# Inducing-point attention and two feed-forward networks on one core: the rows of x requested ahead of three weights

## The edit

The requests for w_out and w_in2 move from between the rows of x to behind the last of them, and w_in, which stood behind the last rows, now stands between the two.

```diff
             for i in range(1, NC):
                 if i == NC - 1:
                     sp.dma_start(x_nat[0:TB_LAST, NF * J:, :], x_last).then_inc(x_in[i], 16)
                 else:
                     sp.dma_start(x_nat[:, i * XT * J:(i + 1) * XT * J, :].rearrange("p (t j) c -> p t (j c)", j=J),
                                  x_tok[:, i * XT:(i + 1) * XT, :]).then_inc(x_in[i], 16)
-                if i == 4:
-                    sp.dma_start(wo1[:], w_out.rearrange("(p b) c -> p b c", b=FB)).then_inc(wo1_in, 16)
-                if i == 7:
-                    sp.dma_start(w2_raw[:], w_in2).then_inc(wi2_in, 16)
+            sp.dma_start(wo1[:], w_out.rearrange("(p b) c -> p b c", b=FB)).then_inc(wo1_in, 16)
             sp.dma_start(wi1[:], w_in).then_inc(wi1_in, 16)
+            sp.dma_start(w2_raw[:], w_in2).then_inc(wi2_in, 16)
```

## What the kernel has to compute

```python
def mab(q, kv):                              # scale = 1 / sqrt(C)
    s = scale * (q @ kv.T);  s = s - s.max(-1)
    a = exp(s);  a /= a.sum(-1) + 1e-9
    return a @ kv

h = mab(inducing, x)                         # x: 12480 x 128, inducing: 32 x 128
y = mab(x, h)                                # 12480 x 128
g = y @ w_in                                 # w_in, w_in2: 128 x 2048
y1 = (max(g, 0) + alpha * min(g, 0)) @ w_out # w_out, w_out2: 2048 x 128
u = y1 @ w_in2
out = (u * cos(u)) @ w_out2                  # 12480 x 128
```

## The kernel as it stood

| | |
|---|---|
| median of 3 runs | 1016.04 us (1015.64 to 1016.75) |
| the profiled execution's own time | 1019.73 us |
| its span in the profile | 1018.0 us |
| PE busy over the span | 989.0 us (97%) |
| DVE, ACT, POOL busy | 812.0, 804.1, 518.9 us |
| chain of work that ended last | PE 91%, DVE 3%, DMA 1% |
| transposes of the tenth chunk begin, and of the eleventh | 33.99 and 36.55 us |
| DVE L759 and L773 in that stretch, one operation | 0.16 and 0.21 us |

### Its profile

The page is one execution under the profiler, slowest core; times in us unless marked ns, Lnnn a source line. Parts: engine busy times, 40 slices in busy tenths (PEclk is TensorE's granted clock), DMA queues, the critical chain, the costliest instruction groups (busy, mean ns, idle before and its releaser), DMA issues.

```text
span 1018.0 us, 14259 instructions
## 1 busy us (share of the span) xinstructions
PE 989.0 (97%) x4709; PEld 792.0 (78%) x4709; DVE 812.0 (80%) x821; ACT 804.1 (79%) x926; POOL 518.9 (51%) x264
## 2 busy tenths in 40 slices
PE   6889999999999999999999999999999999999996
PEld 4447778888888888888888888888888888888875
DVE  6766988888788888888888888888878888888775
ACT  3645888888888888888888888888878888888885
POOL 4202445555645555555555555555555555555564
PEclk9989999999999999999999999999999999999998
DMA  9100000000000000000000000000000000000000
GB/s 343 39 39 1 0 11 1 11 12 1 11 10 0 10 10 0 10 10 0 10 10 0 10 10 0 10 10 0 10 10 0 10 10 6 6 11 8 4 11 15
DMA packets 55804, 17.37 MB, mean 17 GB/s; under 512 B 51968, under 2 KB 52192, under 8 KB 55264
## 3 DMA queue, kind: packets, MB, share of 16 engines
q1 hardware_dynamic: 55584, 16.98, 6.9%
q10 hardware_dynamic: 192, 0.02, 0.0%
HBM read 10.61 MB, written 6.39 MB: 17 GB/s over the span
## 4 chain that ended last, share of the span: by engine, by line
PE 91%; DVE 3%; issue 2%; ACT 2%; POOL 1%; DMA 1%; SPq 0%; DVEq 0%; ACTq 0%; POOLq 0%
PE y_ps L367 17%; PE y_ps L369 17%; PE y_ps L368 17%; PE u_ps L367 8%; PE u_ps L369 8%; PE u_ps L368 8%; PE t_ps L549 8%; PE y_ps L468 1%; PE t_ps L384 1%; POOL gate_lo L1022 1%; PE y_ps L414 1%; DMA x_nat<-in_x 1%; ACT gate_hi L716 1%; PE u_ps L395 1%; PE y_ps L574 1%
## 5 line engine op out<-in xcount | busy, mean ns | idle before, releaser
L1022 POOL TENSOR_TENSOR gate_lo<-gate,gate_hi 128x1024 fp32r<-128x1024 f32 (+1 forms) x199 | 469.7, 2360 | 419.2 <-ACT gate_hi L716 419.2
L696 ACT ACTIVATE turns<-u_ps 128x1024 int32<-128x1024 f32 (+1 forms) x198 | 200.2, 1011 | 152.4 <-PE u_ps L369 152.3
L897 DVE SCALAR_TENSOR_TENSOR angle<-turns,u_ps 128x1024 f32<-128x1024 int32 (+1 forms) x198 | 237.7, 1200 | 82.7 <-ACT turns L696 80.4
L950 DVE SCALAR_TENSOR_TENSOR gate<-u_ps,angle 128x1024 f32<-128x1024 f32 (+1 forms) x197 | 237.6, 1206 | 75.7 <-ACT angle L690 75.5
L917 DVE SCALAR_TENSOR_TENSOR relu_lo<-t_ps,relu_hi 128x1024 fp32r<-128x1024 f32 (+1 forms) x196 | 233.1, 1189 | 4.4 <-ACT relu_hi L702 4.3
L716 ACT ACTIVATE gate_hi<-gate 128x1024 fp32r<-128x1024 f32 (+1 forms) x199 | 206.9, 1040 | 1.7 <-DVE gate L950 1.2
L690 ACT ACTIVATE angle<-angle 128x1024 f32<-128x1024 f32 (+1 forms) x200 | 207.4, 1037 | 1.0 <-DVE angle L897 0.7
L702 ACT ACTIVATE relu_hi<-t_ps 128x1024 fp32r<-128x1024 f32 (+1 forms) x196 | 195.9, 1000 | 5.7 <-PE t_ps L549 5.7
L367 PE MATMUL y_ps<-gate_hi,wo_hi 128*128 128x512 f32 (+1 forms) x398 | 156.5, 393 | 5.7 <-POOL gate_lo L1022 5.3
L367 PE MATMUL u_ps<-y_hi,wi_hi 128*128 128x512 f32 (+1 forms) x396 | 156.4, 395 | 1.0 <-DVE gate L950 1.0
L367 PE MATMUL y_ps<-relu_hi,wo_hi 128*128 128x512 f32 (+1 forms) x402 | 156.7, 390 | 0.1
(11 more groups left out here) (129 smaller groups left out, 851.5 us busy)
## 6 DMA issues: line engine op xcount, KB each, us to landing
out<-out_stage SPq DMA_DIRECT2D x96, 64.0 KB, 2.2
x_nat<-in_x SPq DMA_DIRECT2D x11, 512.0 KB, 11.8
wo<-in_moe_w_out SPq DMA_DIRECT2D x1, 1024.0 KB, 10.6
w_raw<-in_moe_w_in SPq DMA_DIRECT2D x1, 1024.0 KB, 14.0
wi<-in_moe_w_in SPq DMA_DIRECT2D x1, 1024.0 KB, 13.2
w_raw<-in_moe_w_out SPq DMA_DIRECT2D x1, 1024.0 KB, 4.8
x_nat<-in_x SPq DMA_DIRECT2D x2, 256.0 KB, 3.1
x_nat<-in_x SPq DMA_DIRECT2D x1, 96.0 KB, 13.4
```

The lines of the kernel that those rows point to most:

```text
L696: act.activation(turns[:, c.ring, :, 0:c.width()], u_banks(c), ACT.Identity, bias=0.25).then_inc(turns_set, 1)
L897: dve.scalar_tensor_tensor(out=angle[:, c.ring, :, 0:wide], in0=turns[:, c.ring, :, 0:wide], scalar=0.25, in1=u_banks(c), op0=ALU.subtract ...
L950: dve.scalar_tensor_tensor(out=gate_of(e), in0=u_banks(e), scalar=TWO_PI, in1=angle[:, e.ring, :, 0:e.width()], op0=ALU.mult, op1=ALU.mult ...
L1022: pool.tensor_tensor(lo[:, 0:n], gate_of(g)[:, 0:n], hi[:, 0:n], ALU.subtract).then_inc(gate_lo_set, 1)
```

## Forecast, written ahead of the run

PE was taken to bound the kernel, busy for 97%; 6.7 us of hold-ups taken from chunks 4 to 6 and 6.7 us given to chunks 7 to 10 came to about 0, so 1016.2 us, range 1013.4 to 1019.0.

## On the chip

Change in run time: +0.26%.

| | before | after |
|---|---|---|
| median of 7 runs | 1016.91 us (1015.64 to 1019.13) | 1019.75 us (1018.78 to 1021.80) |
| profiled execution's own time | 1019.73 us | 1021.80 us |
| its span in the profile | 1018.0 us | 1020.0 us |
| PE busy | 989.0 us | 989.8 us |
| DVE, ACT, POOL busy | 812.0, 804.1, 518.9 us | 812.6, 804.1, 519.6 us |

The kernel became slower: the ratio of after to before is 1.0026, 95% interval 1.0013 to 1.0038. Busy time all but stands still on every engine (PE 0.8 us more), so no work was added; time was lost in waits and in a slower PE clock. The loss is all in the first 60 us: h is ready 4.79 us later. Of that, 1.01 us is there when chunk 3 begins, 3.78 us come between chunk 3 and chunk 12 (28.42 us before, 32.20 us after), and none after chunk 12, from which h takes 13.16 us in both.

What follows compares the result with a forecast made beforehand.

Steps and rivals of the forecast that it cites:

- what bounds the stretch: First 50 us: PE keeps 2.56 us a chunk and falls behind when DVE is held up.
- the later rows of x were not the limit: First pass: x gets no faster where it matters; later chunks' transposes wait for PE's own work.
- perhaps 5: First pass before the change: two hold-ups cost DVE 6.7 us, of which PE, having slack, loses perhaps 5.
- 6.7 us of hold-ups taken from chunks 4 to 6 and 6.7 us given to chunks 7 to 10, net about 0: First pass: POOL's work on w_out moves to 22 to 33 us, and the same two hold-ups strike later chunks.
- the 2 us that the prediction left for where in a chunk they fall: First pass: where in a chunk the hold-ups fall can move the sum by 2 us either way.
- The prediction counted two: DVE during POOL's work on w_out: two operations held, 2.68 us instead of 0.16 and 4.42 instead of 0.21.
- The strongest way to slower: First pass: hold-ups of 3.6 and 4.5 us, PE's clock falling twice for another 1.7 us: 1019.0 us; slower had chance 0.20.
- w_out's landing: Transfers: w_out lands about 6 us before the transfers' end, near 22 us instead of 14.4.
- not near 28.3: End of transfers, before the change: 2.85 MB in 8.3 us from 20 us on, ending near 28.3 us.
- Half right: w_in2: w_in2 lands near 28 to 30 us; ACT first reads it at 34.73 us and is not moved.
- That remainder, which was to stay at 43.55 us: The remainder of w_in2 starts at 43.55 us, behind ACT's fourth part, and is not moved.

## Review

### Why the prediction was wrong

It forecast no change, 1016.2 us and at most 1019.0; the change costs 0.26% (interval 0.13 to 0.38%), 1019.75 us against 1016.91. The forecast stood on a median of 1016.04 us for the kernel before; the 0.9 us by which seven runs moved that median is not of the change.

The main cause: w_out lands later, so POOL's three operations on it, 10 us in all, begin at 26.0 us in place of 14.4, and hold DVE at worse moments of the first pass: a DVE operation with two operands in SBUF that starts while one of them runs lasts until it ends (2.98 us where 0.16 is usual, in the trace of after). The nine chunks from 3 to 12 (counted from 0) took 28.4 us and now take 32.2, in one trace each. With the request for w_out alone put back they took 28.7 us and the kernel ran at 0.9999 of its old time (0.9986 to 1.0011); with every request as before and POOL alone held back to chunk 7 they took 32.3 us and the ratio was 1.0041 (1.0025 to 1.0057).

- **Right: what bounds the stretch.** The change acts only in the first 60 us, where DVE held up by POOL holds up PE, and the later rows of x were not the limit: until POOL started, chunks 4 to 7 kept 2.56 us each. That the hold-ups of before cost PE "perhaps 5" us was right as well: nine chunks at 2.56 us are 23.0 us, and they took 28.4.
- **Wrong: "6.7 us of hold-ups taken from chunks 4 to 6 and 6.7 us given to chunks 7 to 10, net about 0".** This is the step that failed. The hold-ups did move almost unchanged in length: DVE's held operations lasted 2.68, 0.73 and 4.42 us before, and 2.98, 1.78 and 3.63 us after, 7.8 us against 8.4. Their price on PE is what changed: over the free pace, 5.4 us were taken away and 9.2 us given, more than the 2 us that the prediction left for where in a chunk they fall. One part is which DVE operation is caught. Before, the third and longest of them caught a running sum, which PE can do without for a while; after, it caught a running maximum, which PE's next work waits for. With POOL held back by one chunk only, still ahead of ACT's work on w_in2, the caught operations were already those of after, and 2.4 of the 3.8 us were lost, a longer stretch of PE at half clock included.
- **Missed: the rounding is a hold-up too.** The prediction counted two. Before, POOL's 1.9 us of rounding met a DVE operation with one operand in SBUF, which ran in 0.14 us beside it, and held a running maximum only over its last stretch, 0.73 us; later it meets one with two operands at its start, held for 1.78 us.
- **Underrated: PE's clock.** Before, it fell to half once in these nine chunks, after the third hold-up; after, it fell twice. With added transposes keeping PE busy in the waits, the clock stayed full, the nine chunks took 29.8 us in place of 32.2, and the ratio to the kernel before was 1.0005 (0.9990 to 1.0021). These 2.4 us and the 2.4 us above overlap, since both contain half clock; they do not add up. The strongest way to slower that was named had the second fall in it, but rested it on longer hold-ups, 3.6 and 4.5 us, and these did not come (2.98 and 3.63).
- **Too early: w_out's landing**, forecast near 22 us and measured at 26.0. The last transfer landed near 31 us (request of w_in2 at 14.79 us, 16.1 us to landing) and not near 28.3; in the kernel before it was 29.9 us by the same reading (request of w_in at 16.74 us, 13.2 us to landing), so 1.6 of the 2.6 us of that miss lie in how the end of the transfers was read from the windows of before. By itself this would not have turned the forecast, since a shift of 2.6 us was enough for most of the loss.
- **Half right: w_in2.** ACT never waited for it, but its first part, due in chunk 8, now stands between the hold-up and the copy of x that PE waits for; PE waited 0.79 us there. When the part was moved away this wait vanished, but the clock fell sooner in the same run, so what ACT's part costs alone stays open. With both, full clock and part moved, the nine chunks took 29.0 us and the kernel ran at 0.9986 of its old time (0.9973 to 0.9999), with 0.9 us gained behind chunk 12, where POOL's remainder of w_in2 then begins behind the last running maximum. That remainder, which was to stay at 43.55 us, began at 48.33 us, as late as the chunks ahead of it.

One more microsecond of the 4.8 us by which h is ready later is lost ahead of chunk 3, before POOL does anything; it is told of below, and its cause was not tested.

### What to carry to other kernels

A hold-up has no price of its own: ask which operation of the held engine it catches, and how soon the bounding engine needs that result; a shift by one step of a pipeline can change both. An earlier transfer can be worth something for when its consumer's side effects happen, even where nobody waits for the data. When waits of the bounding engine grow, add what its clock does after them, read from the same work at both levels.

### What the runs showed that was not expected

**The first rows of x came later with all of x requested first.** The first requests are the same in all kernels, up to chunk 4. In the four traces with w_out requested behind chunk 4 (before, w_out alone back, and the two with POOL held), chunk 3 began at 13.24, 12.53, 12.27 and 13.08 us, 12.8 in the mean; in the four with the new order at 14.25, 13.55, 13.82 and 13.35 us, 13.7 in the mean. The groups do not overlap, but they are four traces each, and what the further requests do to the first was not tested.

**The matrix products of the long loop have two paces at full granted clock.** From the timeline of before, the same six products in two places, and the windows around them:

```profile
249.70 0.39 PE L367 MATMUL u_ps<-y_hi,wi_hi 128*128 128x512 f32 x1
...
251.07 0.62 PE L549 MATMUL t_ps<-a_t,hw 128*128 128x512 f32 x2
```

```profile
301.07 0.40 PE L367 MATMUL u_ps<-y_hi,wi_hi 128*128 128x512 f32 x1
...
302.47 0.63 PE L549 MATMUL t_ps<-a_t,hw 128*128 128x512 f32 x2
```

```profile
240.00:260.00 20.00, 20.00 (x91) 16.40 (x90) 16.11 (x16) 16.51 (x18) 10.67 (x5) 1.00 0.00 1
...
300.00:320.00 20.00, 20.00 (x88) 16.19 (x87) 15.88 (x16) 16.66 (x19) 10.74 (x6) 1.00 0.08 13
```

Six products take 1.37 us in one place and 1.40 in the other, 228 and 233 ns each. Stretches at the slower pace come and go in all eight traces, also in those with w_out back or PE filled; what sets the pace was not tested. The profiled execution of before had more of them: from POOL's weights of the fourth tile to those of the last it took 790.2 us, against 788.1 in after and 787.4 to 788.8 in the six other kernels. So the two profiled spans differ by 2.0 us only, though the first pass lost 4.8; 2.1 us of what lies between come from this stretch. A difference of two single spans is not the change's price, and the parts have to be compared by themselves.
